# Attention loads issued three pairs ahead, without waits for earlier loads, from padded rows of k and v

### Which function is being tuned?

```python
for c in range(S // 32):                       # B, H, S, D = 4, 8, 768, 64
    k_full = concat([mem_k, k[:, :, max(0, 32*c - 16):32*c + 40]])   # 8 memory rows, <= 56 keys
    v_full = concat([mem_v, v[:, :, max(0, 32*c - 16):32*c + 40]])
    a = softmax(q[:, :, 32*c:32*c + 32] @ k_full.T / sqrt(D))
    out[:, :, 32*c:32*c + 32] = a @ v_full
x = out.transpose(0, 2, 1, 3).reshape(3072, 512)
e = argmax(x @ w_gate); g = softmax(x @ w_gate)[e]                # 8 experts
x = where(x @ w_skip > 0, x + g * (relu(x @ w1[e]) @ w2[e]), x)
out = maximum(maximum(0, x @ u1), maximum(x @ u2, x @ u3)) @ w_out
```

### What was edited?

A load of k waits for the scores of pairs up to three before it, and a load of v for their sums, where it was four before. The waits for the earlier load of the same kind to have landed are gone. In DRAM, a row of k (4000 bytes) now begins every 4096 bytes and a row of v (6240 bytes) every 6656; the loads still read only the 4000 and 6240 bytes. VectorE copies the logits at the head of a step, ahead of the first softmax part, where it stood between the two parts.

```diff
+AHEAD = SETS - 1
+ROW = 128
+KROW = -(-KCOLS // ROW) * ROW
+VROW = -(-NCH * DV // ROW) * ROW
...
                 if n < SETS:
                     sp.wait_ge(s_zk[i], 2 if i == 0 else 1)
                 else:
-                    sp.wait_ge(s_score, (n - SETS + 1) * GROUPS)
-                if n >= 2:
-                    sp.wait_ge(s_k[(n - 1) % SETS], (n - 1) // SETS * 32 + 32)
+                    sp.wait_ge(s_score, (n - AHEAD + 1) * GROUPS)
                 for h in range(2):
-                    sp.dma_start(k_sb[i][h:P:2, h, :], kT[b, j, h]).then_inc(s_k[i], 16)
+                    sp.dma_start(k_sb[i][h:P:2, h, :], kT[b, j, h, :, 0:KCOLS]).then_inc(s_k[i], 16)
 
             def load_q(n):
-                if n >= 2:
-                    sp.wait_ge(s_q[(n - 1) % SETS], (n - 1) // SETS * 16 + 16)
...
             def load_v(n):
...
                 else:
-                    sp.wait_ge(s_o, (n - SETS + 1) * GROUPS)
-                if n >= 1:
-                    sp.wait_ge(s_v[(n - 1) % SETS], (n - 1) // SETS * 32 + 32)
+                    sp.wait_ge(s_o, (n - AHEAD + 1) * GROUPS)
                 for h in range(2):
-                    sp.dma_start(v_sb[i][h:P:2, h, :, :], vW[b, j, h]).then_inc(s_v[i], 16)
+                    sp.dma_start(v_sb[i][h:P:2, h, :, :], vW[b, j, h, :, 0:NCH * DV]).then_inc(s_v[i], 16)
...
             def attend(b, s):
+                if (at := behind(b, s, 4)) and at[0] == PAIRS - 1:
+                    copy_logits(at[2])
                 if at := behind(b, s, 0):
                     soft(at[1], 0)
-                if (at := behind(b, s, 4)) and at[0] == PAIRS - 1:
-                    copy_logits(at[2])
...
+def rows_of(x, pitch):
+    out = np.zeros(x.shape[:-1] + (pitch,), x.dtype)
+    out[..., :x.shape[-1]] = x
+    return out
...
-        "kT": c(keys.transpose(0, 1, 3, 2).reshape(B, PAIRS, 2, D, KCOLS)),
-        "vW": value_windows(window_blocks(v, mem_v)).reshape(B, PAIRS, 2, WIN, NCH * DV),
+        "kT": rows_of(keys.transpose(0, 1, 3, 2).reshape(B, PAIRS, 2, D, KCOLS), KROW),
+        "vW": rows_of(value_windows(window_blocks(v, mem_v)).reshape(B, PAIRS, 2, WIN, NCH * DV), VROW),
```

### What does the profiler show before the change?

One profiled execution on the slowest core, in us unless ns is written; L12 is line 12 of the kernel. 1 busy time (PEld: TensorE's weight loads), 2 busy tenths in 40 slices (PEclk: granted clock), 3 DMA queues, 4 the chain that ended last, 5 costly groups with the idle time before them and its releaser, 6 DMA issues.

```text
span 669.5 us, 12903 instructions
## 1 busy us (share of the span) xinstructions
PE 644.4 (96%) x4765; PEld 542.6 (81%) x4768; DVE 458.1 (68%) x812; ACT 321.1 (48%) x504; POOL 172.2 (26%) x210
## 2 busy tenths in 40 slices
PE   5889889999999999999999999999999999999998
PEld 4778765788999999988788888888888888888886
DVE  5777768676667666797899883378889516888500
ACT  4445442567555555564455554345455424445311
POOL 6411122576677366405300012100000220000000
PEclk8999999999999999999999999999999999999999
DMA  8899997678676496703501115111101111110011
GB/s 262 308 313 313 309 362 278 222 245 288 210 240 207 161 306 238 251 19 134 199 33 63 64 48 188 48 63 64 60 35 64 55 72 51 44 64 31 1 63 64
DMA packets 32505, 101.07 MB, mean 151 GB/s; under 512 B 6012, under 2 KB 6156, under 8 KB 32336
## 3 DMA queue, kind: packets, MB, share of 16 engines
q1 hardware_dynamic: 26288, 87.12, 38.1%
q0 software_dynamic: 6176, 13.41, 5.7%
HBM read 87.11 MB, written 16.80 MB: 155 GB/s over the span
## 4 chain that ended last, share of the span: by engine, by line
PE 79%; DMA 11%; DVE 4%; SPq 2%; issue 2%; ACT 1%; DVEq 0%; ACTq 0%
PE ps_c L1667 9%; PE ps_c L1668 9%; PE ps_c L1669 9%; DMA k_sb<-kT 7%; PE ps_b L1669 5%; PE ps_b L1668 5%; PE ps_b L1667 5%; PE ps_y L1667 3%; PE ps_h L1667 3%; PE ps_h L1669 3%; PE ps_h L1668 3%; PE ps_y L1668 3%; PE ps_y L1669 3%; PE ps_f L1669 2%; PE ps_f L1667 2%; PE ps_f L1668 2%
## 5 line engine op out<-in xcount | busy, mean ns | idle before, releaser
L1216 DVE TENSOR_TENSOR w_lo<-raw,w_hi 128x1024 fp32r<-128x1024 f32 x64 | 78.2, 1232 | 43.5 <-ACT w_hi L852 42.2
L852 ACT ACTIVATE w_hi<-raw 128x1024 fp32r<-128x1024 f32 x64 | 67.8, 1060 | 48.6 <-PE ps_y L1669 37.0
L1239 DVE TENSOR_TENSOR u_lo<-u_f,u_hi 128x1792 fp32r<-128x1792 f32 x27 | 54.7, 2025 | 45.8 <-ACT u_hi L841 45.7
L1667 PE MATMUL ps_c<-c_hi,u_lo 128*128 128x512 f32 x216 | 84.3, 390 | 1.2 <-ACT f_p L807 0.9
L1669 PE MATMUL ps_c<-c_hi,u_hi 128*128 128x512 f32 x216 | 84.1, 389 | 0.0
L1668 PE MATMUL ps_c<-c_lo,u_hi 128*128 128x512 f32 x216 | 84.0, 389 | 0.0
L1669 PE MATMUL ps_h<-x_hi,w_hi 128*128 128x256 f32 (+1 forms) x256 | 71.9, 281 | 0.0
L1668 PE MATMUL ps_h<-x_lo,w_hi 128*128 128x256 f32 (+1 forms) x256 | 71.9, 281 | 0.0
L1667 PE MATMUL ps_h<-x_hi,w_lo 128*128 128x256 f32 (+1 forms) x256 | 71.4, 279 | 0.1
L792 POOL DMA_INDIRECT out<-f_out,order x16 | 17.6, 1100 | 207.1 <-ACT f_out L807 206.5
L807 ACT ACTIVATE f_u<-ps_c 128x512 f32<-128x512 f32 x58 | 34.7, 598 | 66.7 <-PE ps_c L1669 64.4
(11 more groups left out here) (243 smaller groups left out, 1489.6 us busy)
## 6 DMA issues: line engine op xcount, KB each, us to landing
raw<-wpack SPq DMA_DIRECT2D x64, 512.0 KB, 5.1
u_f<-wunit SPq DMA_DIRECT2D x27, 512.0 KB, 3.3
v_sb<-vW SPq DMA_DIRECT2D x32, 390.0 KB, 4.2
k_sb<-kT SPq DMA_DIRECT2D x32, 250.0 KB, 4.5
q_sb<-qT SPq DMA_DIRECT2D x16, 384.0 KB, 5.0
x_dram<-x_buf SPq DMA_DIRECT2D x4, 1536.0 KB, 11.9
f_in<-x_dram SPq DMA_DIRECT2D x1, 2048.0 KB, 9.1
out<-f_out SPq DMA_DIRECT2D x8, 256.0 KB, 2.0
```

The source lines that it names most:

```text
L852: act.activation(w_hi[c % RING][:, :], raw[:, c % RAW, :], ACT.Copy).then_inc(s_whi, 1)
L1216: dve.tensor_tensor(w_lo[c % RING][:, :], raw[:, c % RAW, :], w_hi[c % RING][:, :].bitcast(F32), ALU.subtract).then_inc(s_wlo, 1)
L1239: dve.tensor_tensor(u_lo[n % UBUF][:, 1:8, :], u_f[n % UBUF][:, 1:8, :], u_hi[n % 2][:, :, :].bitcast(F32), ALU.subtract).then_inc(s_ulo, 1)
L1667: pe.matmul(out_, a_lo, b_hi, start=first, stop=False, skip_group_check=goes_on)
```

### How long did it take before?

| what | before |
|---|---|
| time, median of 3 runs | 672.4 us (672.04 to 672.48) |
| the profiled execution: its time, its span | 671.24 us, 669.5 us |
| TensorE busy | 644.4 us (96%) |
| VectorE busy | 458.1 us (68%) |
| ScalarE busy | 321.1 us (48%) |
| DMA | 101.07 MB, mean 151 GB/s |
| v loads: each, time to landing | 390 KB, 4.2 us |
| k loads: each, time to landing | 250 KB, 4.5 us |
| q loads: each, time to landing | 384 KB, 5.0 us |

### What was predicted before the run?

DMA transfers were taken to bound attention, TensorE following closely. From 6.6 us of free DMA share, TensorE's cap of 9 us and under 1 us for the logits, it counted 5.5 us: 667.0 us, range 662.5 to 671.2.

### What happened to the run time?

The edit saved 0.8% of the run time.

The changed kernel took 667.62 us (median of 7 runs, 664.68 to 669.17) against 672.4 us: 4.8 us less, a quotient of the medians of 0.9929.

The account below looks back on a forecast made before the run.

Parts of the forecast that it names:

- The work behind it, said only to shift: After attention's last load: the tail and the expert stage, TensorE busy 17.00 of 17.00 us from 167 us on, only shift.
- The step that DMA time of 8% stands free and would fill: Attention's loads: transfers stand queued and fill the 7 to 8% of free DMA share; 8% of some 83 us is 6.6 us.
- The step that TensorE caps the gain: Attention, six steps of 5.5 us each between 56.2 and 89.2 us: a step can hardly fall below 4.9 us.
- The 0.6 us a step over 15 steps, 9 us: Attention: the most that TensorE's cap leaves to gain, 15 steps times 0.6 us, 9 us at most.
- The rival, that deeper queues slow the packets: Attention's loads: deeper queues, with k rows a power of two apart, slow packets 3% over 83 us, about 675 us; slower: 0.10.
- That aligned rows may add some: Attention's loads of k and v: if aligned rows speed packets, there is more gain; no size given.
- The copy of the logits, put at under 1 us: VectorE's copy of the logits, 0.2 us, three times: moving it is worth under 1 us.

### Why was the prediction right, and where its sum was not?

**The main cause.** The time fell because loads no longer wait for earlier loads to land. With the waits alone changed, and rows and logits as before, the kernel took 666.65 us, 0.9917 of the time before (0.9893 to 0.9941), the whole gain; with the rows alone changed it took 673.61 us, 1.0007 (0.9982 to 1.0033). Of the two changed waits it is that for landing: with it gone, the buffer wait still that of before (four pairs ahead), and rows and logits as changed, the time was 668.3 us, 0.9939 (0.9923 to 0.9954). TensorE's waits for q between 16 and 84 us fell from 7.4 us to none.

**The total.** Forecast were 667.0 us in a range of 662.5 to 671.2 us; measured were 667.62 us. The direction and the place came out. That the amount did too, 4.8 us by the medians against 5.5 forecast, is luck in part: all 5.5 us were to lie in attention, and in the two profiles the routing starts only 3.0 us earlier. The work behind it, said only to shift, takes 568.4 us before and 567.5 us after, and most of these 0.9 us arise where the profile before shows TensorE at its half clock for 3.4 us and the one after does not.

**The step that DMA time of 8% stands free and would fill, 6.6 us.** It filled in part. From 16 to 33 us the share rose from 0.92 to 0.99, and from 50 to 84 us from 0.93 and 0.91 to 0.95 and 0.97; but from 33 to 50 us it fell from 0.90 to 0.85. Loads now waited for TensorE's sums to free buffers, 27.7 us of SyncE's queue in all; with the looser buffer wait, four pairs ahead, the share there was 0.99, and nothing was gained over three ahead. That the loads could end so much earlier was a bound that never came to bear: when transfers stop setting the pace, their free share is no longer time to be gained.

**The step that TensorE caps the gain.** A cap by the engines' own work was right, and its height nearly so; its owner and the sum drawn from it were not. A step was put at no less than 4.9 us; the last eight take 4.99 us on average after and 5.41 us before, 3.4 us gained in all. With q, k and v loaded for the first four pairs only, and no load behind that, the same steps take 5.01 us, so faster loads would not shorten them further. The chain of waits after the change runs over VectorE there, not TensorE; with one operation of VectorE's normalization left out it runs over TensorE alone, at 4.82 us over the last seven steps against 4.94. The two engines stand about 0.1 us apart, and the forecast saw one of them. The 0.6 us a step over 15 steps, 9 us, counted every step as equal: the first seven gained nothing, with the scores of the eighth pair starting at 45.99 us before and 46.44 us after.

**The term that was left out.** In those first steps the gain was taken back by a pause of 2.50 us in TensorE, in the first step of the loop, and 0.89 us in a later step. With loads for four pairs only, the eighth pair starts at 42.39 us and both are gone. The first pause ends 1.3 us after a packet of 16,384 bytes on a DMA queue named "instruction", here called a code packet. That the late packet is its cause is shown as far as moving goes: holding one pair's loads back moved the packet from 31.5 to 28.6 us and took that pause away, and a pause of 2.09 us came with the next packet instead. Of the 0.89 us, 0.84 are idle time after the same number of products, 714, at which four pairs ahead paused 1.75 us, so they are most likely of the same kind. What holds the packet back was not tried. Deeper queues are not its only condition: with the rows alone changed, where loads still waited for landings, TensorE paused 1.28 us at that place too.

**The rival, that deeper queues slow the packets.** Loads do land 0.5 us later after their issue (v 4.7 against 4.2 us, k 5.0 against 4.5, q 5.5 against 5.0), but they are issued a step earlier, and nothing waits for them. Four pairs ahead in place of three moved 411 GB/s instead of 368 between 16 and 33 us, and gained nothing over three: 668.3 us, with pauses of 2.27 and 1.75 us.

**The rows and the logits.** That aligned rows may add some was left open; they add nothing that can be measured. The copy of the logits, put at under 1 us, costs 1.3 us of TensorE's waits between 16 and 84 us at its old place once the loads are fast, but with it and the old rows there the total is not longer, 0.9917 of the time before against 0.9922; its worth lies below what these runs resolve.

### What carries over to other kernels?

Waits that only keep transfers in order, where buffers already protect the data, can cost time when the consumer waits for the transfer: read both sides, the consumer's wait for data and the issuing queue's wait for landing, before removing them. The gain to expect is the consumer's own step without loads against its step with them, not the free share of DMA time. Past the depth at which the consumer stops waiting, more queued loads gave nothing here, and may delay other traffic such as code.

### What did the runs show of the hardware?

A code packet of 16,384 bytes seems to stand behind loads that are already queued. With loads for four pairs only, and none in flight, the one for the first step of the loop started at 26.6 us, in the changed kernel at 31.5 us, with one pair's loads held at 28.6 us; TensorE reached that step at 27.8, 28.2 and 28.2 us. In the kernel before, with one load of a kind in flight, the packet also started at 28.6 us, and TensorE, at that step at 29.3 us, did not pause. TensorE went on 1.3 us after the packet's end in the changed kernel (32.4 to 33.8 us) and 1.6 us after it where the pause came a step later (36.9 to 38.5 us). When the packet was asked for is in no record, so the delay itself is inferred.

The Trainium skill, "Runtime: NRT & Kernel Launch", section "Instruction fetch mechanics", says that engines refill their instruction store in blocks of 16 KiB through a DMA queue, at a cost that is mostly hidden. The size agrees with the packets here; hidden it was for that step in the kernel before and with loads for four pairs only, and not in the changed kernel, where TensorE paused 2.50 us. The Trainium skill, "DMA: Bandwidth & Descriptors", section "Queues, rings and completion order", says that an engine takes turns between its queues packet by packet, a packet being typically some 9 to 17 descriptors (single transfer orders). How long a code block would wait by that, no run here shows: where the 4.9 us passed by which it started later under queued loads is not in the trace.

Rows laid 4096 and 6656 bytes apart in place of 4000 and 6240 changed no landing time of k and v (4.5 and 4.2 us with either).
